# First expert stage in tiles of 256 rows, with three split passes, streamed second weights and gate columns in the second layer

## The edit

A tile of the first expert stage has 256 rows. There are at most 46 such tiles (39 + 7), and the lists that the second stage searches have 92 columns where they had 85. For each tile ScalarE copies the expert's weights, the rows and the hidden values to fp32r ("high"), VectorE subtracts to get "low", and TensorE does three passes. The second weights come from DRAM for each tile. The hidden values are produced already transposed. The second gate is multiplied into the second weights ahead of the stage (128 transposes and 128 small matmuls on TensorE, 16 copies on VectorE, between the last 17 third steps), and eight more columns of the second layer give the logits.

```diff
-NT = N // P + E - 1
+TR = 2 * P
+T1 = N // TR + E - 1
+NT = T1 * TR // P
-NTP = 88
+NTP = NT
+DG = D + E
+W2_HALVES = (1, 1, 1, 4, 1, 1, 1, 1, 1, 1, 1, 1, 1, 1, 0, 0, 0)
...
 # SyncE
-            for e in range(E):
-                sp.dma_start(w2s[:, e, :, :], A["moe_w2"][e].rearrange("(k p) d -> p k d", p=P)).then_inc(s_w2, 16)
+            load_w2(0)
+            sp.wait_ge(s_w2tl, 3)
+            load_w2(1)
+            with sp.Fori(1, T1 - 1) as i:
+                sp.wait_ge(s_yr, n_y)
+                store_tile(row_y)
+                sp.wait_ge(s_w2tl, n_w)
+                load_w2(i_w)
...
 # TensorE, ahead of the stage
+            def w2_transpose(n):
+                e, half = divmod(n, 2)
+                pe.wait_ge(s_wf[e % 2], 16 * (e // 2 + 1))
+                if n:
+                    pe.wait_ge(s_wtc, n)
+                for k in range(KD):
+                    for f in range(4):
+                        last = pe.transpose(ps[:, k, f * P:(f + 1) * P],
+                                            w2f[:, e % 2, 4 * half + f, k * P:(k + 1) * P], ident[:, :])
+                last.then_inc(s_wt, 1)
+
+            def w2_gate2(n):
+                pe.wait_ge(s_wtc, n + 1)
+                for f in range(4):
+                    for k in range(KD):
+                        last = pe.matmul(ps[:, 3, (4 * n + f) * E:(4 * n + f + 1) * E],
+                                         w2d[:, k, f * P:(f + 1) * P], wg2[:, k, :],
+                                         start=(k == 0), stop=(k == KD - 1))
...
 # TensorE, one tile
-            def hidden_transpose(i):
...
+            def hidden(i, first=False):
+                pe.wait_ge(s_x1h, i + 1)
+                pe.wait_ge(s_x1l, i + 1)
+                pe.wait_ge(s_w1th, 2 * i + 2)
+                pe.wait_ge(s_w1tl, 2 * i + 2)
+                parts = [(w, x, k) for k in range(KD) for w, x in ((w1th, x1h), (w1th, x1l), (w1tl, x1h))]
+                for f in range(KF):
...
+                    for n, (w, x, k) in enumerate(parts):
+                        last = pe.matmul(ps[:, 1 + f // 2, f % 2 * TR:(f % 2 + 1) * TR],
+                                         w[:, k, f * P:(f + 1) * P], x[:, k, :],
+                                         start=(n == 0), stop=(n == len(parts) - 1))
...
+            def result(i, first=False):
+                for s in range(2):
...
+                    for f in range(KF):
...
+                        for n, (h, w) in enumerate(((h1h, w2th), (h1h, w2tl), (h1l, w2th))):
+                            last = pe.matmul(ps[:, 5 + s, 0:DG], h[:, f, s * P:(s + 1) * P], w[:, f, :],
+                                             start=(f + n == 0), stop=(f == KF - 1 and n == 2))
+                    last.then_inc(s_dd, 1)
...
-            with pe.Fori(2, NT) as i:
+            with pe.Fori(1, T1 - 1) as i:
                 hidden(i)
                 tile_transpose(i + 1)
-                result(i - 1)
-                hidden_transpose(i)
+                result(i)
...
 # ScalarE, one tile
+            def tile_steps(i, first=False, last=False):
+                tile_w2_high(i, 0)
+                tile_w2_high(i, 1)
+                tile_hidden_high(i, 0)
+                tile_w2_high(i, 2)
+                for b in range(1, 4):
+                    tile_hidden_high(i, b)
+                if not last:
+                    tile_x_high(i + 1)
+                    tile_w1_high(i + 1)
+                copy_y(i, 0, first)
...
 # VectorE, one tile
-            def logits2(i):
...
+            with v.Fori(0, T1 - 2) as i:
+                tile_steps(i)
+                tile_x_low(i + 1)
+                tile_w1_low(i + 1)
```

More of the change, by code:

```diff
@@ L134, in tables @@
     t["iota128"] = np.tile(np.arange(P), (P, 1)) * 1.0
-    t["tile0"] = np.tile(np.arange(NT) * P, (P, 1)) * 1.0
+    t["tile0"] = np.tile(np.arange(T1) * TR, (P, 1)) * 1.0
     t["part"] = p[:, None] * 1.0
@@ L173, in third_steps, with w2_halves @@
     return range(at, at + steps[q])
+def w2_halves(n):
+    at = sum(W2_HALVES[:n])
+    return range(at, at + W2_HALVES[n])
 def sequence_order():
@@ L218, in build @@
             pass
+        with nc.sbuf_tensor("tile_w1_high", [P, KD, F], F32R) as w1th, \
+                nc.sbuf_tensor("tile_w1_low", [P, KD, F], F32R) as w1tl, \
+                nc.sbuf_tensor("tile_w2_high", [P, KF, DG], F32R) as w2th, \
+                nc.sbuf_tensor("tile_w2_low", [P, KF, DG], F32R) as w2tl, \
+                nc.sbuf_tensor("tile_x_high", [P, KD, TR], F32R) as x1h, \
+                nc.sbuf_tensor("tile_x_low", [P, KD, TR], F32R) as x1l, \
+                nc.sbuf_tensor("tile_hidden_high", [P, KF, TR], F32R) as h1h, \
+                nc.sbuf_tensor("tile_hidden_low", [P, KF, TR], F32R) as h1l:
+            pass
+        a1 = 2 * KD * F + 2 * KF * DG + 2 * KD * TR + 2 * KF * TR
         split_a = 2 * KD * F + 2 * KF * D
@@ L522, in build @@
         s_tl = sem("tails_copied")
-        s_w2 = sem("w2_in")
+        s_te = sem("tile_experts_known")
+        s_wf = [sem(f"w2_to_transpose_in{u}") for u in range(2)]
+        s_wt = sem("w2_transposed")
+        s_wtc = sem("w2_transposed_copied")
+        s_wg = sem("w2_gate2_done")
+        s_wgc = sem("w2_gate2_copied")
+        s_w2n = sem("w2_of_tile_in")
         s_xs = sem("tile_in")
         s_a = sem("tile_transposed")
[L526 to L538, removed]
+        s_x1h = sem("tile_x_high_ready")
+        s_x1l = sem("tile_x_low_ready")
+        s_w1th = sem("tile_w1_high_ready")
+        s_w1tl = sem("tile_w1_low_ready")
+        s_w2th = sem("tile_w2_high_ready")
+        s_w2tl = sem("tile_w2_low_ready")
+        s_b = sem("hidden_done")
+        s_h1h = sem("tile_hidden_high_ready")
+        s_h1l = sem("tile_hidden_low_ready")
+        s_dd = sem("moe1_done")
+        s_yr = sem("moe1_copied")
+        s_lf = sem("logits2_copied")
         s_low = sem("spectrum_low")
         s_wc = sem("mix_weights_split")
-        s_yst = sem1("moe1_stored")
+        s_yst = sem("moe1_stored")
         block = ctx.enter_context(nc.Block())
@@ L685, in select_rows, with load_w2f @@
                                    ALU.mult, ALU.add).then_inc(s_list, 1)
+        def load_w2f(q, e):
+            if e >= 2:
+                q.wait_ge(s_wt, 2 * e - 2)
+            q.dma_start(w2f[:, e % 2, :, :], A["moe_w2"][e].rearrange("(k p) d -> p k d", p=P)
+                        ).then_inc(s_wf[e % 2], 16)
         NCH3 = BATCH * len(CHUNKS)
@@ L888, in _ @@
                 b, q = divmod(u, QN)
+                if u == 2 * QN:
+                    load_w2f(pool, 0)
+                    load_w2f(pool, 1)
                 pool.wait_ge(s_vb, u + 1)
@@ L893, in _ @@
                                    ).then_inc(s_vst[u % 2], 16)
+            for e in range(2, E):
+                load_w2f(pool, e)
             for u in range(2):
@@ L898, in _ @@
             pool.wait_ge(s_gst, 16)
-            with pool.Fori(0, NT + 1) as i:
+            with pool.Fori(0, T1) as i:
                 wait_reg((s_idx, i + 1))
[L901 to L905, removed]
+                for s in range(2):
+                    pool.indirect_dma_start(xs[:, s, :], None, rows1,
+                                            bass.IndirectOffsetOnAxis(ap=idx_now[:, s:s + 1], axis=0),
+                                            bounds_check=TP * GC, oob_is_err=False).then_inc(s_xs, 16)
+                for s in range(2):
+                    pool.indirect_dma_start(gate_now[:, s:s + 1], None, gates,
+                                            bass.IndirectOffsetOnAxis(ap=idx_now[:, s:s + 1], axis=0),
+                                            bounds_check=TP * GC, oob_is_err=False).then_inc(s_gt, 16)
             def gather(k):
@@ L1022, in _ @@
                 first_pair(p)
-            pe.wait_ge(s_gin, 32)
[L1025 to L1033, removed]
+            def w2_transpose(n):
[9 more added lines that the diff above has]
+            def w2_gate2(n):
+                if n == 0:
+                    pe.wait_ge(s_zv, PAIRS // 2)
+                pe.wait_ge(s_wtc, n + 1)
[4 more added lines that the diff above has]
+                                         start=(k == 0), stop=(k == KD - 1))
+                last.then_inc(s_wg, 1)
+            pe.wait_ge(s_gin, 32)
             pe.wait_ge(s_d64, 16)
@@ L1053, in _ @@
             idft64_unit(UN - 1)
-            for t in third_steps(UN):
+            for n, t in enumerate(third_steps(UN)):
                 third_step(t)
+                for half in w2_halves(n):
+                    if half:
+                        w2_gate2(half - 1)
+                    if half < 2 * E:
+                        w2_transpose(half)
             pe.wait_ge(s_cnt, 1)
@@ L1066, in _ @@
                                      lst1[0:TP, g % 2, :, :, c],
-                                     start=(g + c == 0), stop=(g * LC + c == NTP - 1))
+                                     start=(g + c == 0), stop=(g * LC + c == GC - 1))
```

(152 more changed lines are left out.)

207 lines of the change are left out of this document (94 added, 113 removed).

## The computation

```python
def _moe_ref(x, modality_id, w_gate, modality_bias, w1, w2):   # first expert stage, E=8, D=256, F=1024, N=9984
    logits = x @ w_gate + modality_bias[modality_id]
    e_idx = np.argmax(logits, axis=1)
    ...
    for e in range(E):
        mask = e_idx == e
        h = np.maximum(x[mask] @ w1[e], 0.0)
        out[mask] = gate_w[mask, None] * (h @ w2[e])

def _moe2_ref(x, w_gate, w1, w2):                              # second expert stage
    cap = N // E
    logits = x @ w_gate
    order = np.argsort(-logits.flatten())
    ...                          # each token to an expert by falling logit, at most cap tokens per expert
    for e in range(E):
        mask = assigned == e
        h = np.maximum(x[mask] @ w1[e], 0.0)
        out[mask] = h @ w2[e]
```

## The kernel as it stood

| what | value |
|---|---|
| median time (3 runs) | 1888.36 us (1887.1 to 1888.46) |
| profiled execution, its own time | 1888.88 us |
| profiled execution, its span | 1886.8 us |
| TensorE matmul busy | 1703.5 us (90%) |
| TensorE weight load busy | 1354.2 us (72%) |
| VectorE busy | 1167.9 us (62%) |
| ScalarE busy | 455.7 us (24%) |
| mean granted TensorE clock | 0.933 of full speed |
| chain that ended last | TensorE 76%, VectorE 17%, DMA 3% |

### Its profile

How to read it: one execution, slowest core, us unless ns; L and a number is a source line. 1 busy time by engine, 2 the same in 40 slices (tenths; PEclk the granted TensorE clock), 3 DMA queues, 4 the chain that set the end, 5 groups by cost and what they waited for, 6 DMA issues and landing times.

```text
span 1886.8 us, 34097 instructions
## 1 busy us (share of the span) xinstructions
PE 1703.5 (90%) x10826; PEld 1354.2 (72%) x10827; DVE 1167.9 (62%) x3706; ACT 455.7 (24%) x929; POOL 419.0 (22%) x421
## 2 busy tenths in 40 slices
PE   4999999848999999999999993499999999989998
PEld 2788888524667767666666662379788887979798
DVE  1454444063666666666666666787968787786861
ACT  1223333200222222222222220032222323232332
POOL 1111111001222222222222220204040403223042
PEclk7999999556999999999999995599999999999999
DMA  7677463590111111111111110202111111202120
GB/s 229 189 203 228 149 183 107 189 310 15 34 34 34 31 34 34 32 33 34 34 34 34 34 31 4 72 1 93 53 56 46 56 51 50 69 33 88 41 73 28
DMA packets 74836, 145.52 MB, mean 77 GB/s; under 512 B 15613, under 2 KB 54270, under 8 KB 70694
## 3 DMA queue, kind: packets, MB, share of 16 engines
q1 hardware_dynamic: 56342, 101.61, 16.7%
q0 software_dynamic: 18400, 42.61, 8.2%
HBM read 90.91 MB, written 53.26 MB: 76 GB/s over the span
## 4 chain that ended last, share of the span: by engine, by line
PE 76%; DVE 17%; DMA 3%; issue 2%; SPq 1%; ACT 0%; POOL 0%; POOLq 0%; DVEq 0%
PE ps L1085 16%; PE ps L1105 15%; PE ps L1188 9%; PE ps L1174 6%; PE ps L971 5%; DVE region_b L585 5%; PE ps L1094 4%; PE ps L1132 3%; PE ps L1151 3%; PE ps L995 2%; PE ps L945 2%; PE ps L981 2%; PE ps L956 2%; PE ps L1016 2%; PE ps L1141 1%
## 5 line engine op out<-in xcount | busy, mean ns | idle before, releaser
L1105 PE MATMUL ps<-region_a,region_c 128*128 x1360 | 307.8, 380 | 2.1 <-DVE region_c L1577 1.7
L1085 PE MATMUL ps<-region_b,region_c 128*128 x680 | 308.2, 596 | 1.3 <-DVE region_c L1567 1.3
L1105 PEld LDWEIGHTS ps<-region_a,region_c 128*128 128x128 f32 x1360 | 252.1, 190 | 33.0 <-issue 2.6
L1583 DVE CUSTOM_DVE_ANT_0 region_c<-region_c,region_a 128x256 f32<-128x256 f32 x680 | 245.0, 423 | 9.9 <-ACT region_c L1319 1.5
L901 POOL DMA_INDIRECT region_c<-rows_mixed,rows_of_tile_now x86 | 96.3, 1119 | 577.3 <-DVE rows_of_tile_now L1571 460.6
L1085 PEld LDWEIGHTS ps<-region_b,region_c 128*128 128x128 f32 x680 | 123.5, 192 | 124.9 <-issue 124.8
L914 POOL DMA_INDIRECT region_b<-rows_after_moe,rows_of_expert x80 | 95.5, 1194 | 523.5 <-DVE rows_of_expert L684 501.5
L1188 PE MATMUL ps<-expert_w_high,hidden_high 128*128 128x256 f32 (+1 forms) x640 | 187.8, 293 | 0.0
L1188 PE MATMUL ps<-expert_w_low,hidden_high 128*128 128x256 f32 (+1 forms) x640 | 182.2, 285 | 0.0
L1188 PE MATMUL ps<-expert_w_high,hidden_low 128*128 128x256 f32 (+1 forms) x640 | 181.4, 283 | 0.0
L1309 ACT ACTIVATE region_c<-ps 128x512 f32<-128x512 f32 x170 | 101.5, 597 | 246.7 <-PE ps L1085 246.7
(11 more groups left out here) (215 smaller groups left out, 3040.7 us busy)
## 6 DMA issues: line engine op xcount, KB each, us to landing
region_c<-in_moe_w SPq DMA_DIRECT2D x16, 1024.0 KB, 6.4
rows_after_moe<-region_c SPq DMA_DIRECT2D x85, 130.0 KB, 1.9
region_b<-stage_out SPq DMA_DIRECT2D x80, 128.0 KB, 3.1
stage_out<-region_a POOLq DMA_DIRECT2D x80, 128.0 KB, 3.2
region_b<-in_moe_w SPq DMA_DIRECT2D x8, 1024.0 KB, 10.5
region_a<-in_moe_w SPq DMA_DIRECT2D x8, 1024.0 KB, 11.9
stage_out<-region_b SPq DMA_DIRECT2D x24, 320.0 KB
region_a<-stage_out SPq DMA_DIRECT2D x24, 320.0 KB
```

The source lines that it names most:

```text
L1085: last = pe.matmul(ps[:, 1 + h, :], xT[:, k * P:(k + 1) * P], w1s[:, bass.ds(e, 1), k, h * 512:(h + 1) * 512].rearrange("p a f -> p (a f)" ...
L1105: last = pe.matmul(ps[:, 5, 0:D], hT[:, k * P:(k + 1) * P], w2s[:, bass.ds(e, 1), k, :].rearrange("p a f -> p (a f)"), start=(k == 0), sto ...
L1583: last = v.tensor_tensor_reduce(yw[:, e, :], yr[:, 0:D], wg2b[:, e, :], 1.0, 0.0, ALU.mult, ALU.add, lgt[:, e:e + 1])
```

## On the chip

Change in run time: -3.2%.

The kernel takes 1826.84 us (median of 4 runs, 1822.57 to 1832.2) where it took 1888.41 us (median of 4, 1887.1 to 1889.11): a ratio of 0.9676 with a 95% interval of 0.9648 to 0.9705. It is faster. The profiled execution took 1824.66 us, its span is 1822.7 us.

What follows compares the result with a forecast made beforehand. TensorE was taken to bound the first expert stage. From 1888 us, minus 102 (stage), plus 55 (folding), 8 (wider search) and 6 (routing and first tile) gave 1855 us, range 1818 to 1905 us.

Steps and rivals of the forecast that it cites:

- A tile takes 12.5 us, the stage gives 102 us: First expert stage: 46 tiles of 12.5 us take 575 us where 85 tiles took 677 us, 102 us less.
- the added half microsecond: First expert stage: 12.0 us of TensorE per tile taken as 12.5, as VectorE's next first-weight split ends close to TensorE's need.
- The folding ahead costs 55 us: Ahead of the first stage: 128 transposes and 128 gate matmuls on TensorE, 0.215 us each at 1.2 GHz, add 55 us.
- The 0.215 us taken for one small gate matmul: Ahead of the first stage: price of one gate matmul, from 10.1 us for 47; the same was estimated for a transpose.
- this way out (the extra work lifts the clock): Ahead of the first stage: the extra work lifts the clock and costs 30 us, which gives a kernel of 1830 us.
- The wider search costs 8 us: Second stage: searching 92 columns instead of 85 adds about 8 us, by the search's share of the chain.
- Routing and a first tile behind two gathers cost 6 us: Start of the first stage: longer routing and a first tile that waits behind two gathers add about 6 us.
- The strongest way to slower: First stage: tiles wait in second-weight ring, split and VectorE's queue, taking 13.8 us; stage 635 us, kernel 1915 us.

## Looking back

### Why the prediction was right, and which of its terms were off

The kernel was forecast at 1855 us, in a range of 1818 to 1905 us, faster with a chance of 0.76; it took 1826.84 us. The direction and the main mechanism were right, and the gain of 62 us was larger than the 33 us forecast. Part of the closeness is luck: terms that were 31 and 13 us too dear stood against one that was 14 us too cheap, and the second of them was priced from a misread row.

The main cause is the cheaper products of the first expert stage. Three fp32r matmuls of 256 columns, 0.12 us each, do the work of one plain fp32 matmul of 0.43 us, and TensorE is the engine that sets the stage. With the three passes replaced by one plain fp32 matmul, and the new tiling kept, a tile took 14.47 us instead of 12.00, and the stage 674.0 us instead of 560.3: 113.7 of the 133.2 us that the stage gained come from the passes. The Trainium skill, page "FP8 and Floating Point Precision", section "TensorE Precision Notes", says that true fp32 makes four passes through the array; the trace agrees roughly: 16 plain matmuls of 256 columns took 6.91 us, 0.432 us each, and 48 fp32r ones took 5.75 us, 0.120 us each, a ratio of 3.6. The other 19.5 us are the structure. Gains are the transposes of the hidden values that fell away (0.87 us for each 128 rows before) and an end of the stage without VectorE's gate sums. Losses are eight more columns in the second layer, and 46 tiles of 256 rows where 85 of 128 were enough. Each unused tile of 256 rows costs 12 us: with 43 tiles instead of 46 the stage was 36.8 us shorter.

Point by point, with the spans of the two traces:

- "A tile takes 12.5 us, the stage gives 102 us" was too low: it gave 133.2 us. The tile takes 12.00 us, TensorE's own time, which the prediction had worked out and then raised by half a microsecond (0.5 us x 46 = 23 us). Another 8 us is the end of the stage, which the sum left out: before the change the stage ended with two rounds of VectorE's gate sums on its chain and took 693 us with start and end, not 85 x 7.96 = 677 us.
- The reason for the added half microsecond, that VectorE's split of the next first weights comes close to when TensorE wants it, was right as an observation and priced wrongly: it came 0.65 us early, so it cost nothing. VectorE and ScalarE were busy for 8.5 and 8.1 us of a tile (141.0 and 135.1 us of 200), where 9.3 and 9.2 were forecast. With a third of the second layer's matmuls left out the tile went only from 12.00 to 11.88 us, and TensorE waited 1.49 us in each for that split. The wait is there as soon as TensorE gets faster.
- "The folding ahead costs 55 us" was 42.3 us in the profiled run, and 46.6, 51.9 and 56.1 us in three other kernels with the same code up to there. The size came near by two errors that pull apart. The 0.215 us taken for one small gate matmul was that of one record, and such a matmul has two. With the prediction's own prices the 128 gate matmuls take 55 us and the 128 transposes 28 us more, 83 us in all. Against that stands the clock: it was taken at the lower level throughout, and was 0.70 of full speed in the fastest of these kernels. So the folding took 56.7 us of TensorE, and the third steps around it got 10.7 us shorter (48.7 us where they took 59.4). The prediction had named this way out (the extra work lifts the clock), at a cost of 30 us and a kernel of 1830 us. The clock did rise, but the cost was 42.3 us, so 1826.84 us is near 1830 for other reasons. With half of the folding (the gate multiplied into the weights of four experts) the kernel took 1813.66 us, and the first routing operation started 16 us earlier.
- "The wider search costs 8 us" was the term most wrong: the stretch from the first comparison to the end grew by 22.4 us. With 86 columns instead of 92 it was 742.6 us, as good as the 742.9 us of before. By an estimate about 15 of the 22 us are the work of the wider search, nearly twice the forecast, and about 7 us are the clock. The estimate comes from the seven expert steps that hold a search. They grew by 20.2 us together, and the part of full speed that they miss grew from 8.4 to 19.7 us; steps of the same kernel at different clocks show that a missing microsecond cost about 0.6 us. At full clock such a step took 84.2 us before and 86.0 us with 92 columns. The width was not simply 85 before, either: VectorE worked on 85 columns, TensorE on 88. The prediction had no term for the clock in that stage.
- "Routing and a first tile behind two gathers cost 6 us" was 4.5 us.
- The strongest way to slower, a ring of streamed second weights with tiles of 13.8 us, did not come: the 1 MB of a tile landed in 5.4 us (median), and TensorE had no wait at all from 600 to 1000 us.

Summed, the errors are -31 us on the stage, -13 on the folding, +14 on the search and -1.5 on the start, which takes 1855 us to about 1824 us, the time of the profiled execution.

What stays open: why the clock fell for longer with 92 columns was not taken apart (longer comparisons, longer list pieces and their order came together). The traces show only where. In the seven expert steps with a search it fell 1.6 to 2.8 us after the first group of the short list matmuls began, in three of the steps before the change and in six after it. Ahead of that group TensorE had waited for VectorE for 0.6 us before the change and for 0.9 us after it. Also open is why the stretch ahead of the stage varied by 14 us between traces of the same code: it is seen only beside its clock (0.70 in the shortest, 0.65 in the longest).

### What to carry to other kernels

Price a precision split by the distance between matmul starts in the trace, not by the mean duration of one (0.28 us here against a distance of 0.12 us), and compare it with the plain matmul of the same columns. Before a row's count is used as a number of matmuls, compare it with the code: here a gate matmul has two records, which halved its price. When a stage becomes shorter, look at which other chain in its loop was only just hidden: here the next gain on TensorE would have been worth 0.1 us a tile. Tiles that are padded to a larger size also lengthen everything later that runs over the padded rows, here by 22.4 us in the second stage, of which about 7 us are a clock that fell for longer.

### What the runs showed of the hardware

- TensorE's granted clock stood at 0.50 (the 1.2 GHz level) from 340 to 388 us before the change, with TensorE busy for nearly all of it. With the folding's transposes and small matmuls put between the same steps it was 0.54 to 0.70 on the mean, moving between the two levels. Half of the folding had 0.53. So work added to a stretch of low clock can raise that clock and shorten the work around it (48.7 us of third steps beside the whole folding, 57.8 beside half of it, 59.4 without), by an amount that differs from run to run.
- Six more columns in a search that shares TensorE with large matmuls took the missing clock of that stage from 9.8 to 20.5 us ((1 - granted clock) x time, summed). A missing microsecond cost about 0.6 us of time there: the same step took 87.7, 88.9 and 89.8 us with 1.7, 3.4 and 5.1 us missing.
- Inside the second stage's seven steps with a search the clock fell to 0.50 only 1.6 to 2.8 us after the first group of short list matmuls began. With groups of 22 matmuls and a wait of 0.6 us ahead of them it fell in three steps of seven (85 and 86 columns), with a group of 24 and a wait of 0.9 us in five or six (92 columns).
- 1 MB of weights in 1 KB pieces for each 12 us, with gathers and stores beside them, moved at 132 GB/s in all and landed in 5.4 us, no later than the 6.2 us of the same size in the second stage.
